# Computing the up product of an FFN unit two units ahead of its down product, instead of one

**Profiler page.** How to read it: one execution, slowest core, us unless ns; L and a number is a source line. 1 busy time by engine, 2 the same in 40 slices (tenths; PEclk the granted TensorE clock), 3 DMA queues, 4 the chain that set the end, 5 groups by cost and what they waited for, 6 DMA issues and landing times.

```text
span 740.9 us, 11884 instructions
## 1 busy us (share of the span) xinstructions
PE 723.9 (98%) x3951; PEld 622.3 (84%) x3952; DVE 460.5 (62%) x1021; ACT 342.2 (46%) x665; POOL 131.8 (18%) x161
## 2 busy tenths in 40 slices
PE   8899999999999989999999999999999999999995
PEld 8799999999999878888888888888888788888884
DVE  7999999999999854554433433447767723232361
ACT  5787878887778733333312322122455211111150
POOL 4344333444333100000000000000001121212131
PEclk9999999999999999999999999999999999999999
DMA  7455454554544320000300001005063610101010
GB/s 176 112 154 148 133 143 131 144 152 133 149 109 108 113 79 1 1 0 1 115 1 0 1 1 57 1 1 210 32 224 109 252 58 29 58 29 58 29 54 9
DMA packets 36642, 61.38 MB, mean 83 GB/s; under 512 B 6031, under 2 KB 18015, under 8 KB 36576
## 3 DMA queue, kind: packets, MB, share of 16 engines
q1 hardware_dynamic: 33936, 52.80, 24.4%
q0 software_dynamic: 2400, 7.34, 3.0%
q10 hardware_dynamic: 240, 0.39, 0.2%
HBM read 38.18 MB, written 9.96 MB: 65 GB/s over the span
## 4 chain that ended last, share of the span: by engine, by line
PE 93%; DVE 3%; ACT 1%; DMA 1%; issue 1%; SPq 1%; ACTq 0%; POOL 0%; DVEq 0%; POOLq 0%
PE ps L1500 55%; PE ps L1555 9%; PE ps L1570 9%; PE ps L1542 4%; PE ps L1543 4%; PE ps L1584 3%; PE ps L1520 2%; PE ps L1802 2%; PE ps L1720 1%; PE ps L1774 1%; DVE neg_max L825 1%; PE ps L1706 1%; PE ps L1742 1%; DVE pt_lo L840 1%; PE ps L1601 1%
## 5 line engine op out<-in xcount | busy, mean ns | idle before, releaser
L1500 PE MATMUL ps<-x_parts,w_in_hi 128*128 128x512 f32 x384 | 118.3, 389 | 0.0
L902 DVE TENSOR_TENSOR g_sb<-g_sb 128x512 f32<-128x512 f32 x48 | 33.2, 691 | 124.3 <-ACT g_sb L1319 124.3
L1255 ACT ACTIVATE probs<-ps,row_bias,row_scale 128x768 f32<-128x768 f32 x96 | 95.4, 993 | 20.6 <-DVE row_bias L831 20.5
L1267 ACT ACTIVATE pt_hi<-ps 128x384 fp32r<-128x384 f32 x192 | 84.4, 491 | 30.9 <-PE ps L1555 29.2
L840 DVE TENSOR_TENSOR pt_lo<-ps,pt_hi 128x384 fp32r<-128x384 f32 x192 | 97.1, 548 | 0.8 <-ACT pt_hi L1267 0.8
L825 DVE TENSOR_REDUCE neg_max<-ps 128x1 f32<-128x768 f32 x96 | 91.4, 952 | 8.8 <-PE ps L1543 8.8
L1319 ACT ACTIVATE g_sb<-ps 128x512 f32<-128x512 f32 x48 | 28.7, 597 | 142.6 <-PE ps L1500 142.6
L1555 PE MATMUL ps<-ident,probs 128*128 128x128 f32 x576 | 83.4, 279 | 2.6 <-DVE pt_lo L840 2.6
L1500 PEld LDWEIGHTS ps<-x_parts,w_in_hi 128*128 128x128 f32 x384 | 72.0, 188 | 14.9
L1555 PEld LDWEIGHTS ps<-ident,probs 128*128 128x128 f32 x576 | 64.2, 140 | 22.0 <-issue 16.0
L1500 PE MATMUL ps<-w_out_hi,g_hi 128*128 128x512 f32 x188 | 75.4, 401 | 0.9 <-DVE g_lo L910 0.9
(11 more groups left out here) (228 smaller groups left out, 1254.7 us busy)
## 6 DMA issues: line engine op xcount, KB each, us to landing
w_in_raw<-in_moe_w_in SPq DMA_DIRECT2D x16, 256.0 KB, 3.1
w_out_raw<-in_moe_w_out SPq DMA_DIRECT2D x16, 256.0 KB, 3.2
early_w<-in_moe_w SPq DMA_DIRECT2D x8, 512.0 KB, 6.8
second_w<-in_moe_w SPq DMA_DIRECT2D x8, 512.0 KB, 6.6
w_raw<-in_moe_w SPq DMA_DIRECT2D x4, 1024.0 KB, 8.8
kq_raw<-in_q SPq DMA_DIRECT2D x16, 192.0 KB, 3.9
v_nat<-in_v SPq DMA_DIRECT2D x16, 192.0 KB, 3.4
x_pairs<-x_pair SPq DMA_DIRECT2D x8, 384.0 KB, 2.4
```

The costliest lines, as they stand in the source:

```text
L902: nc.vector.tensor_tensor(g_sb[:, m, :], g_sb[:, m, :], g_sb[:, m, :], ALU.mult).then_inc(g_step, 1)
L1255: nc.scalar.activation(probs[:, m, :].rearrange("p (c n) -> p c n", c=2), banks(2 * m, 2), ACT.Exp, bias=row_bias[:, m:m + 1], scale=row_s ...
L1267: nc.scalar.activation(pt_hi[:, c, a * HT:(a + 1) * HT, x * P:(x + 1) * P], ps[:, 4 + a, 0:HALF].rearrange("p (k n) -> p k n", n=P), ACT.C ...
L1500: ins = nc.tensor.matmul(out, stationary[a], moving[b], start=first and (a, b) == passes[0], stop=last and (a, b) == passes[-1])
```

**Old kernel.**

| | before |
|---|---|
| median of 3 runs | 742.77 us (742.24 to 742.91) |
| the profiled execution | 742.69 us, span 740.9 us |
| PE busy | 723.9 us (98%) |
| DVE busy | 460.5 us (62%) |
| ACT busy | 342.2 us (46%) |
| PE in the chain that ended last | 93% |

**Reference program.**

```python
def _moe_ref(x, w_in, w_out, s, b):      # the FFN: x 1536x512, w_in 512x2048, w_out 2048x512
    h = x @ w_in
    r = np.maximum(h, 0.0)
    g = s * (r * r) + b
    return (g @ w_out).astype(np.float32)

def reference(**kwargs):
    attn_out = _attn_ref(**attn_kwargs)
    B, H, S, D = attn_out.shape
    x = np.ascontiguousarray(attn_out.transpose(0, 2, 1, 3)).reshape(B * S, H * D)
    x = _moe_ref(x=x, **moe_kwargs)
    return _moe2_ref(x=x, **moe2_kwargs)   # picks one of 8 experts for each token
```

**Modification.** Two up products are issued before the loop, and within it the up product of unit n+2, not n+1, is issued ahead of the down product of unit n. The number of instructions is the same, and so are the buffers: `g_sb`, `g_hi`, `g_lo` and the PSUM banks of the up product stay at two.

```diff
             pe.wait_ge(w_in_split, 1)
             pe.wait_ge(gate_loaded, 32)
             hidden(0)
+            hidden(1)
             for n in range(NC * KF):
                 c, ft = n // KF, n % KF
-                if n + 1 < NC * KF:
-                    hidden(n + 1)
+                if n + 2 < NC * KF:
+                    hidden(n + 2)
                 between(c, ft)
                 if c < NC - 1 and KF // 2 <= ft < KF // 2 + KD:
                     x_transpose(c + 1, ft - KF // 2)
```

**Estimate beforehand.** The prediction took TensorE to bound the FFN stage, with only the entry's wait to win: 742.77 less 0.87 gives 741.9 us, range 741.0 to 743.1.

**Effect.** Run time stayed within half a per cent, down by 0.16%.

| | before | after |
|---|---|---|
| median of 15 runs (lowest to highest) | 742.58 us (741.73 to 743.22) | 741.32 us (739.94 to 742.76) |
| ratio, 95% interval | | 0.9984 [0.9977, 0.9991] |
| span of the profiled execution | 740.9 us | 739.3 us |
| that execution's own time | 742.69 us | 741.10 us |
| FFN stretch: start of the first up product to start of the transposes behind the last down product | 547.89 - 266.98 = 280.91 us | 546.34 - 266.81 = 279.53 us |

The kernel became faster by 0.16%: 1.2 us at this ratio, with an interval from 0.7 to 1.7 us.

A forecast was written before the change was run, and what follows sets the result against it.

The forecast's parts named there:

- the wait at the FFN's entry: Before the first down product: TensorE idle for 0.87 us, released by g_lo; a second up product ahead covers it.
- the forecast 0.87 us: Whole kernel: the only gain is the entry's idle time, 742.77 less 0.87, a change of 0.12%.
- TensorE is the limit within the FFN: FFN from 290 to 360 us: TensorE busy 70.00 of 70.00 us, so more lookahead wins nothing there.
- nothing is won at the last product: Last down product: g_hi there near 544.5, TensorE wants it at 545.0; nothing lost, nor won.
- the end has slack after the change: Last unit: transpose, rounding and weight pieces precede the last ReLU, yet g_hi is some 0.5 us early.
- The rival: At the end: the slack is missing and TensorE waits up to 2.7 us, giving 744.6 us; slower had chance 0.10.

The follow-up runs named there:

- the fourth: Two VectorE operations with unread output put in ahead of g_lo of unit 0, against the kernel before: 743.91 us against 742.54 us, ratio 1.002.

**Why the prediction was right, and where its sum was short.**

The main cause of the measured gain is the wait at the FFN's entry. The first unit has to go through ReLU, square, scale, g_hi and g_lo before its down product can start. Before, only the second unit's up product covered that time, and TensorE stood still for the rest; now the third unit's covers it too. With the lookahead of two in the first units alone the kernel took 741.34 us against 742.54, and the FFN stretch, from the first up product to the transposes behind the last down product, was 279.82 us, against 280.91 before and 279.53 with the whole change. So 1.09 of 1.38 us lie at the entry. The kernels' times alone (a gain of 0.7 to 1.7 us) could not tell the forecast 0.87 us from 1.38; the start times in the traces do.

- That TensorE is the limit within the FFN and that nothing is won there: right. From 290 to 536 us it is busy 246.00 of 246.00 us before and after, and from the first down product to the next-to-last the same work takes 268.52 us both times, the slow start behind the entry's wait left out.
- That the wait at the entry is covered: right. It shows as 0.87 us before and isn't there after. Two VectorE operations whose result nobody reads, put in ahead of the first g_lo, made the stretch 0.98 us longer in the kernel before and 0.00 us in the changed one, where g_lo has 1.80 us to spare.
- That this is worth 0.87 us: short by 0.26. The term was taken from the idle column, which counts from the modelled end of a matmul (0.39 us after its start) while matmuls of a run start 0.23 us apart. The gap from start to start cost 1.03 us beyond that spacing, and the product behind it took 2.82 us instead of 2.72, so the wait cost 1.13. The Trainium skill, Perfetto Trace Analysis, in "Tensor Engine Instruction (MATMUL, LD_WEIGHTS)", says that the end time of such a record is estimated from the size of the instruction and an SBUF delay and not observed; the trace agrees, with 0.39 us shown at a spacing of 0.23.
- That nothing is won at the last product: wrong by 0.26 us. The prediction took the last down product's start, 545.01 us, for the time at which TensorE wanted it. It was already late: g_hi of the last unit ended at 544.96 and the weight load that reads it was held for 0.36 us. The prediction rests on the matmul rows there, and they show no idle time. With the lookahead of two in the last units alone the stretch was 280.68 us, 0.23 under before, and that wait was gone.
- That the end has slack after the change: right in direction, thin in fact. The moved transpose and ScalarE's other work now stand ahead of the last ReLU. The chain from that transpose's start to the end of g_hi was put at 5.5 us (539.0 to 544.5), with 0.5 us to spare, and took 543.32 - 537.71 = 5.61. Against the matmul's start at 543.62 that leaves 0.30 us, but against its weight load at 543.39 only 0.07, and before the change the load followed the end of g_hi by 0.05. The rival, a new wait at the end of up to 2.7 us, didn't come true, but there is hardly any slack left.
- The sum was 0.87 us, where the stretch lost 1.38 and the kernel's time 1.2 (0.7 to 1.7). The place and the mechanism at the entry were right. That the time came out so close is in part luck: both misreadings point the same way, and they are small beside 742 us.

The lookahead in the 30 or so units between costs and wins nothing that the traces show: entry and end alone gave 1.09 + 0.23 = 1.32 of the 1.38 us.

**What to carry to other kernels.**

In a software pipeline that keeps its engine busy in the steady state, more lookahead can win only where the pipeline fills and where it drains, so price those two places and not the loop. Price a wait of TensorE from start to start of matmuls, beyond their usual spacing, and with the slower product behind it. Look at the weight loads as well: here a late stationary operand (the one that the weight load brings in) showed there and not in the matmul rows.

**What the runs showed of the hardware.**

- The wait of TensorE at the entry cost more than its idle column says: 0.87 us there was 1.13 us of time in the trace, and taking it away alone saved 1.09. Between 0.87 and 1.13 lie 0.16, the overlap of pipelined matmuls (0.39 shown, 0.23 spacing), and 0.10, the slower start behind the wait (first two matmuls 0.30 us apart; a product of 2.82 instead of 2.72 us).
- A wait of 0.36 us on a weight load, with no idle time in the matmul rows, cost 0.23 to 0.26 us at the last product.
- The stretch between two marks in one trace came out within 0.1 us of what was worked out in three of four experiments (279.82 for 279.8, 280.68 for 280.65, 279.53 for 279.53), and in the fourth 0.2 us off. The kernel's own time, from 11 runs of each experiment, had an interval of about 0.1% (0.7 us) to either side.
